# Keeping two columns of h between groups, and x's rows on 64-byte lines, in an RWKV and MLP kernel

## The edit

`begins(g)` and `ends(g)` say whether a group computes its own outer columns. After the change only the first and the last group of a sequence do, on their outer side; groups 1 and 2 compute 256 columns as groups 4 and 5 do, and GpSimd's copies out of groups 0 and 1 and into groups 1 and 2 are added. x's rows, 258 elements apart before, are 272 elements (17 lines of 64 bytes) apart, with the third column of the window on a line. Small tensors share one.

```diff
-        x_hi = [sb(f"x_hi{s}", [P, KD, WIN], F32R) for s in range(WSLOTS)]
-        x_lo = [sb(f"x_lo{s}", [P, KD, WIN], F32R) for s in range(WSLOTS)]
+        small = sb("small", [P, 16])
+        own, table, less = small[:, 0:2], small[:, 2:3], small[:, 3:4]
...
+        LINE = 16
+        XROW = -(-(WIN - 2 + LINE) // LINE) * LINE
+        def window_rows(name):
+            return sb(name, [P, KD, XROW], F32R)[:, :, LINE - 2:LINE - 2 + WIN]
+        x_hi = [window_rows(f"x_hi{s}") for s in range(WSLOTS)]
+        x_lo = [window_rows(f"x_lo{s}") for s in range(WSLOTS)]
...
         def begins(g):
-            return g < 4 or g * G % SEQ == 0
+            return g * G % SEQ == 0
 
         def ends(g):
-            return g < 3 or (g + 1) * G % SEQ == 0
+            return (g + 1) * G % SEQ == 0
...
                 if SLOT[i] in AFTER_GATING:
                     sp.wait_ge(s_g, JF)
+                    sp.wait_ge(s_kept, kept(0, JF - 1))
...
                     if not begins(n):
                         pool.wait_ge(s_g, q - HBUFS + 1)
+                        if q == JF:
+                            wait_for(pool, emptied(1) + emptied(2))
                         pool.wait_ge(s_kept, kept(n - 1, j))
                         pool.tensor_copy(h[:, 0:2], h_kept[:, j, :]).then_inc(s_back, 1)
```

More of the change, by code:

```diff
@@ L77, in rwkv_mlp_kernel @@
         opens = sb("opens", [P, RUN + 1], BF16)
-        own = sb("own", [P, 2])
         u_all = sb("u_all", [P, HD])
-        table = sb("table", [P, 1])
         cols = sb("cols", [P, TAPS * JF + KD])
@@ L115, in rwkv_mlp_kernel @@
         state = [sb(f"state{i}", [P, PAIRS, 2 * D]) for i in range(2)]
-        x_hi = [sb(f"x_hi{s}", [P, KD, WIN], F32R) for s in range(WSLOTS)]
-        x_lo = [sb(f"x_lo{s}", [P, KD, WIN], F32R) for s in range(WSLOTS)]
         h_all = sb("h_all", [P, HBUFS * WIN])
+        xc_hi, xc_lo = sb("xc_hi", [P, KD, GP], F32R), sb("xc_lo", [P, KD, GP], F32R)
+        small = sb("small", [P, 16])
+        own, table, less = small[:, 0:2], small[:, 2:3], small[:, 3:4]
+        mv = small[:, 4:4 + 2 * G].rearrange("p (b o) -> p b o", b=G)
+        vare, mhalf, rstd = small[:, 8:8 + G], small[:, 10:10 + G], small[:, 12:12 + G]
+        stats = sb("stats", [P, G, 6])
+        h_kept = sb("h_kept", [P, JF, 2])
+        g_hi = [sb(f"g_hi{i}", [P, GP], F32R) for i in range(2)]
+        g_lo = [sb(f"g_lo{i}", [P, GP], F32R) for i in range(2)]
+        a_hi, a_lo = g_hi, g_lo
         cg = sb("cg", [P, (HBUFS + 2) * GP])
@@ L126, in rwkv_mlp_kernel @@
         rows = g_sb[0][0:TAPS * JF + KD, 0:P]
-        g_hi = [sb(f"g_hi{i}", [P, GP], F32R) for i in range(2)]
-        g_lo = [sb(f"g_lo{i}", [P, GP], F32R) for i in range(2)]
         x2 = sb("x2", [P, G, DM])
         xc = cg[:, 0:G * DM].rearrange("p (b n) -> p b n", b=G)
[L133 to L141, removed]
         stage = [x2[:, :, :].rearrange("p a n -> p (a n)"), cg[:, 0:PIECE], h_all[:, 0:PIECE],
                  sb("raw", [P, PIECE])[:, :], *(t[:, :] for t in lent)]
+        LINE = 16
[4 more added lines that the diff above has]
+        x_lo = [window_rows(f"x_lo{s}") for s in range(WSLOTS)]
         RAW, AFTER_GATING = 3, (1, 2)
```

## The computation

```python
# attention: B=2, H=8, S=768, D=48, a state of D x D per head
cur   = u * k[t] (outer) v[t]
y[t]  = r[t] @ (state + cur)
state = w[t][:, None] * state + k[t] (outer) v[t]
# first MLP on x = y (B, S, 384), d_ff = 1024, a convolution of 3 taps along S
h    = relu(x @ w_in)
conv = conv_w[0]*h[s-1] + conv_w[1]*h[s] + conv_w[2]*h[s+1]     # zero beyond the sequence
x    = (h * sigmoid(conv)) @ w_out
# second MLP, d_ff = 1536
out  = x + relu(layernorm(x) * g_ln @ w_ch1) @ w_ch2
```

## The kernel as it stood

| | before |
|---|---|
| time, median of 3 runs | 343.94 us |
| span of the profiled execution | 343.4 us |
| TensorE (PE) busy | 332.1 us, 97% |
| VectorE (DVE) busy | 244.0 us, 71% |
| ScalarE (ACT) busy | 141.6 us, 41% |
| GpSimd (POOL) busy | 68.7 us, 20% |
| share of PE in the chain that ended last | 90% |

### One profiled run, no edit

One profiled execution on the slowest core, in us unless ns is written; L12 is line 12 of the kernel. 1 busy time (PEld: TensorE's weight loads), 2 busy tenths in 40 slices (PEclk: granted clock), 3 DMA queues, 4 the chain that ended last, 5 costly groups with the idle time before them and its releaser, 6 DMA issues.

```text
span 343.4 us, 8553 instructions
## 1 busy us (share of the span) xinstructions
PE 332.1 (97%) x3184; PEld 311.3 (91%) x3184; DVE 244.0 (71%) x529; ACT 141.6 (41%) x343; POOL 68.7 (20%) x152
## 2 busy tenths in 40 slices
PE   6888999999999999999999999999999999999996
PEld 6767868999998999999899999899999999998996
DVE  4988788999897777597767598687785612766222
ACT  2215765636474222374312275412374412754110
POOL 5654001242301132000324010332030100100100
PEclk9989999999999999999999999999999999999999
DMA  9956825923143320344521354140000100000101
GB/s 153 221 128 190 279 72 155 258 42 57 23 71 68 52 69 3 45 51 65 113 52 19 44 85 56 38 90 2 2 4 0 42 6 2 0 3 1 48 0 46
DMA packets 89251, 22.79 MB, mean 66 GB/s; under 512 B 83423, under 2 KB 87674, under 8 KB 89210
## 3 DMA queue, kind: packets, MB, share of 16 engines
q1 hardware_dynamic: 87984, 21.84, 31.4%
q10 hardware_dynamic: 1226, 0.41, 0.7%
HBM read 19.87 MB, written 2.36 MB: 65 GB/s over the span
## 4 chain that ended last, share of the span: by engine, by line
PE 90%; DVE 4%; ACT 1%; DMA 1%; issue 1%; POOL 1%; DVEq 0%; ACTq 0%; POOLq 0%
PE hid L621 14%; PE hid L625 12%; PE hid L622 12%; PE acc L633 7%; PE acc L634 7%; PE acc L641 4%; PE acc L640 3%; PE acc L1484 3%; PE pair_a L1405 3%; PE pair_a L633 2%; PE y_ps L1442 2%; PE pair_a L634 2%; PE pair_b L634 2%; PE pair_b L641 2%; PE pair_b L633 2%; PE pair_a L640 2%
## 5 line engine op out<-in xcount | busy, mean ns | idle before, releaser
L1071 ACT ACTIVATE g_hi<-hid 128x256 fp32r<-128x256 f32 x58 | 22.2, 384 | 93.9 <-PE acc L641 80.8
L621 PE MATMUL hid<-xc_hi,w_hi 128*128 128x256 f32 x216 | 54.8, 286 | 1.3 <-DVE xc_lo L1304 0.8
L1324 DVE SCALAR_TENSOR_TENSOR g_lo<-hid,g_hi 128x256 fp32r<-128x256 f32 x58 | 24.4, 420 | 43.0 <-ACT g_hi L1071 43.0
L622 PE MATMUL hid<-xc_hi,w_lo 128*128 128x256 f32 x216 | 52.9, 277 | 0.0
L1092 DVE SCALAR_TENSOR_TENSOR cg<-h_all,cols,cg 128x256 f32<-128x256 f32 x96 | 46.1, 481 | 8.5 <-ACT cg L1034 7.7
L621 PEld LDWEIGHTS hid<-xc_hi,w_hi 128*128 128x128 f32 x216 | 40.6, 188 | 3.9 <-ACT xc_hi L1063 1.5
L622 PEld LDWEIGHTS hid<-xc_hi,w_lo 128*128 128x128 f32 x216 | 40.6, 188 | 0.0
L633 PE MATMUL acc<-w_hi,g_hi 128*128 128x384 f32 x116 | 40.0, 345 | 0.0
L634 PE MATMUL acc<-w_lo,g_hi 128*128 128x384 f32 x116 | 39.1, 337 | 0.0
L621 PE MATMUL hid<-x_hi,win_hi 128*128 128x258 f32 (+1 forms) x144 | 38.5, 296 | 0.4 <-ACT x_hi L983 0.3
L622 PE MATMUL hid<-x_hi,win_lo 128*128 128x258 f32 (+1 forms) x144 | 36.7, 283 | 0.0
(11 more groups left out here) (196 smaller groups left out, 762.1 us busy)
## 6 DMA issues: line engine op xcount, KB each, us to landing
v_in<-in_v SPq DMA_DIRECT2D x12, 192.0 KB, 3.2
lent<-in_moe_w_ch SPq DMA_DIRECT2D x6, 384.0 KB, 5.3
lent<-in_moe_w_in SPq DMA_DIRECT2D x6, 256.0 KB, 4.6
lent<-in_moe_w_out SPq DMA_DIRECT2D x4, 384.0 KB, 6.9
w_two<-in_w SPq DMA_DIRECT2D x6, 192.0 KB, 5.7
k_two<-in_k SPq DMA_DIRECT2D x6, 192.0 KB, 5.2
bv<-in_k SPq DMA_DIRECT2D x6, 192.0 KB, 3.2
ruk<-in_r SPq DMA_DIRECT2D x6, 192.0 KB, 3.0
```

The lines of the kernel that those rows point to most:

```text
L621: pe.matmul(out_ps, wh, xh, start=i == 0, stop=False)
L622: pe.matmul(out_ps, wl, xh, start=False, stop=False)
L1071: act.activation(relu_parts(n, j)[0], hid[j % 2][:, 0:GP], ACT.Relu)\
L1324: dve.scalar_tensor_tensor(out=low, in0=hid[j % 2][:, 0:GP], scalar=0.0, in1=high.bitcast(F32), op0=ALU.max, op1=ALU.subtract).then_inc(s_ ...
```

## Timing with the edit

Change in run time: +6.7%.

| | before | after |
|---|---|---|
| time, median (6 runs each) | 344.0 us (343.79 to 345.74) | 366.75 us (366.59 to 371.12) |
| ratio, 95% interval | | 1.0669 [1.0633, 1.0705] |
| span of the profiled execution | 343.4 us | 364.9 us |

The change made the kernel 22.75 us slower. From the page of the kernel after: busy times, the slices in tenths, the head of the chain, and the two groups whose idle time grew most.

What follows compares the result with a forecast made beforehand. The prediction took TensorE to bound the kernel (busy 97% of the span, 90% of the chain). Sum: 343.9 - 2.5 + 15.4 = 356.8, rounded up to 357 us for the refilling; range 353 to 361 us.

Steps and rivals of the forecast that it cites:

- two blocks of slack: TensorE in group 2: it runs on to 153.43 us, where block 2's projection wants g_hi, made 1.43 us after the tap.
- the end of the wait: Group 2: r's multiplication for tile 8 starts only at 165.80 us, after a row load SyncE issues at 162.53.
- The stand of 15.4 us: TensorE in group 2 stands some 15.4 us, from 153.43 until g_hi; nothing behind gives it back.
- the forecast end near 168.9: Group 2: g_hi for block 2's projection forecast at about 168.4 to 168.9 us, the tap having waited until about 167.0.
- What follows the wait: Behind group 2's wait: only the sum of 356.8 us rounded up to 357 for the refilling.
- Groups 1, 4 and 5 should show no such wait: Claim that TensorE's wait for GpSimd's copy arises in group 2 and not in these three groups; no time charged.
- The gain of 2.5 us: 288 shorter passes of groups 1, 2, 4 and 5, x's rows on lines: 2 to 3 us, taken as 2.5.

## Looking back

### Why the prediction was wrong, though its main mechanism was right

The forecast was 357 us, 13 above before; measured were 366.75, 22.75 above. The main cause of the slowdown is the one forecast: GpSimd works its list in order, and a multiplication of the attention that waits for a row load stood in it ahead of the copy of two columns of h that block 3 of group 2 now needs (h is made in 8 blocks a group). TensorE waited 16.39 us for it, and group 2's product took 40.26 us instead of 22.02. With that one item moved behind the group it took 21.74 us, and the kernel 350.05. With it and two smaller ones moved, the kernel took 344.71 us beside 344.11.

- **That TensorE bounds the kernel and has two blocks of slack behind the block that waits.** Right. The chain forecast came link by link: row load, multiplication, copy, ScalarE's middle tap of the convolution, g_hi (the gated h), TensorE's projection of it.
- **That the end of the wait is set by the row load and doesn't depend on group 2.** Right: the load left SyncE at 163.46 us, 162.53 before, behind three sets of 16 transfers. With that load put ahead of them, and GpSimd's order left alone, the kernel took 350.61 us.
- **The stand of 15.4 us: mis-sized by a block.** The forecast took the tap at 150.35 us for that of block 3 and the projection at 153.43 for that of block 2. Counted from the group's first block, they are at 148.65 and 151.30. From 151.30 to the forecast end near 168.9 would have been 17.6 us. TensorE waited 16.39, since group 2 began 1.91 us later than before and the load left only 0.93 us later. That the forecast came within 1 us of the wait is in part luck: the wrong row took 2.1 us off, and the later start, not forecast, took 1.0.
- **What follows the wait, put at nothing but rounding.** Behind it the granted clock was 0.50 for some 4 us, and the way from that projection to the group's end took 14.60 us where it took 12.79. Idle matmuls in the wait held the clock at 1.00 and left 13.91 us, so 0.7 us are the clock's. The other 1.1 us remain at full clock; 0.56 of them are a wait for g_hi while VectorE was busy 3.96 of 4 us, and the rest wasn't taken apart.
- **"Groups 1, 4 and 5 should show no such wait": the step that failed outright.** Group 1 lost 3.65 us. The forecast asked what each copy has to wait for, and not what GpSimd's other items have to wait for now that they stand behind copies, which wait for blocks of h. A multiplication came 2.6 us later, though group 1 began 1.8 us earlier, and held VectorE for 3.05 us; a memset came 7.4 us later, and the load of k behind it held VectorE for 2.17 us. With both items moved ahead of the group, and the one of group 2 behind it, groups 1 and 2 took 22.51 and 21.77 us.
- **The gain of 2.5 us: too large, and more than lost again.** The forecast took back the whole distance between x's passes and xc's, read as 0.006 to 0.01 us from rounded rows and durations, on the 288 passes of x in groups 1, 2, 4 and 5. They did get shorter, but from 120.4 to 117.5 ns, about 1 ns of it in groups 1 and 2 by the two columns: 0.8 us in all. And the passes of xc, the second MLP's operand, half as many again as all of x's (648 beside 432), went from 114.3 to 117.2 ns, 1.9 us in all, because the change also moved xc and all around it. The layout alone took 1.72 us more from the first product to the last matmul. The forecast counted only the tensor that the change speaks of.

The sum: 2.84 us more in group 2 than the 15.4, 3.65 in group 1, 2.5 not gained and 1.2 lost elsewhere behind the start, less the 0.6 that the stretch ahead of the first product gained as the attention's tensors lay 64 bytes lower (29.2 beside 29.8 us, where the clock didn't fall in it), 9.6 in all, beside a miss of 9.85 (22.75 less 12.9).

### What to carry to other kernels

When an item is put into the list of an engine that works in order, ask both ways: what stands ahead of it and what that waits for, and who waits for what now stands behind it. Count blocks from the first instruction of the stage; a row that looks like the right one may be the next. And a change of layout is a change for every tensor behind it: time the passes of the others too.

### What the runs showed of the hardware

- Moving xc, the operand that streams through the second MLP's first product, by 64 bytes, from 64 to 0 within 128, and what lies behind it with it, took its passes from 114.3 to 118.5 ns from one to the next (medians 276 to 282 ns each) and the kernel from 343.96 to 347.46 us (ratio 1.0066 [1.0034, 1.0098], 2.4 us between executions of equal clock). By 256 and 512 bytes it changed neither (114.3 and 114.5 ns). Both places are on lines of 64 bytes, so such lines are not the whole rule. The Trainium skill says in "SBUF — State Buffer", section "SBUF: two separate sides", that on the engines' side only the shared port pair causes contention and that PE never waits on anyone. No run here tells whether the slower passes are contention or something else.
- TensorE's granted clock was at its full level, 2.4 GHz, until it stood for 16.39 us; it fell within that wait, and the first 4 us of matmuls behind it ran at half, 1.2 GHz. After waits of 0.64 and 1.39 us within 2.7 us it fell to half for some 3 us in the kernel where only the multiplication ahead of group 2's copy was moved, and so it did after 0.80 and 1.39 us in the changed kernel with 240 idle transposes added; after 1.39 us alone, in the changed kernel, it didn't. The Trainium skill's "TensorE: Matmul & The Clock Gate", in "Part 1: The HAM clock gate", says that the throttled state is the default and activity releases it; the trace agrees, with 0.50 behind the wait and 1.00 where idle transposes filled it.
- The half clock cost 0.7 us and not the 2 that its length suggests, since TensorE at full clock, 1.8 us ahead by the next block, then stood 0.56 us for g_hi, with VectorE busy 3.96 of 4 us.
- A set of 16 transfers kept SyncE, which issues them, for 7.7 to 9.4 us, about 0.5 us apiece. The same set took 7.71 us in the changed kernel and 9.26 us with group 2's multiplication moved, which has the wait of 0.64 us above. The single load behind three such sets left 25.4 us after the first of them began.
- The kernel before with the attention's tensors 64 bytes lower took 29.18 us ahead of the first product; with xc and what lies behind it moved instead, by 256 and 512 bytes, it took 29.77 and 29.89. The clock stayed full there in all three. The first one's ratio to before was 0.9961 [0.994, 0.9982]. No run shows why.
